# Experts' weights split beside the batches' products and kept in DRAM; hidden rows of tiles 2 to 33 turned by VectorE

## The diff under test

Beside each of the steps 8 to 135 of the dense stage one piece (128 x 512) of the experts' weights is loaded, ScalarE copies its high part, GpSimd subtracts its low part, and both are stored to `w_split` in DRAM. In the expert stage a layer's split weights come back in one DMA of 4 MB, straight into the slot of `W`. VectorE splits none of these weights any more. Instead it turns the hidden rows of tiles 2 to 33 from SBUF to SBUF, with 16 transposes of 32x32 blocks for each tile; tiles 0, 1 and 34 on keep TensorE's transposes. The copies and subtractions of the hidden rows come in two halves of the tile's tokens. The core of the diff:

```diff
+    UNIT = 512
+    UNITS = 2 * K * FE // UNIT
+    SLOTS = 4
+    SPLIT_FROM = 8
+    NQ = E * UNITS
+    HALF = P // 2
...
+    w_split = nc.dram_tensor("w_split", [E, P, EW], F32).ap()
...
-            spare = dense.enter_context(nc.sbuf_tensor("spare", [P, 4 * CH], F32R))
+            units = dense.enter_context(nc.sbuf_tensor("units", [P, SLOTS, 2 * UNIT], F32R))
...
-        h_raw = u[:].rearrange("p b n -> p (b n)")
+        h_raw = u[:].rearrange("p b n -> p (b n)").rearrange("p (k s) -> p k s", s=P)
+        h_cols = th[:].rearrange("p b n -> p (b n)").rearrange("p (k s) -> p k s", s=P)
...
+        unit = [units[:, i, :].bitcast(F32) for i in range(SLOTS)]
+        unit_lo = [units[:, i, 0:UNIT] for i in range(SLOTS)]
+        unit_hi = [units[:, i, UNIT:2 * UNIT] for i in range(SLOTS)]
+        unit_raw = [units[:, i, 0:UNIT].bitcast(F32) for i in range(SLOTS)]
+        W1 = [W[:, EW * i:EW * i + EW // 2].bitcast(F32) for i in range(2)]
+        W2 = [W[:, EW * i + EW // 2:EW * (i + 1)].bitcast(F32) for i in range(2)]
...
+        def raw_unit(q):
+            e, i = q // UNITS, q % UNITS
+            return w_experts[e, i // 2 * P:(i // 2 + 1) * P, UNIT * (i % 2):UNIT * (i % 2 + 1)]
+        def split_layer(e, layer):
+            return w_split[ds(e, 1), :, EW // 2 * layer:EW // 2 * (layer + 1)].rearrange("o p n -> (o p) n")
 
...
-            for t in range(1, B):
-                if t + 1 < B:
+            def store_unit(q):
+                sp.wait_ge(unit_lo_made, q + 1)
+                sp.dma_start(w_split[q // UNITS, :, 2 * UNIT * (q % UNITS):2 * UNIT * (q % UNITS + 1)], unit[q % SLOTS]
+                             ).then_inc(unit_stored[q % SLOTS], 16)
+            def load_unit(q):
+                if q >= SLOTS:
+                    sp.wait_ge(unit_stored[q % SLOTS], 16 * (q // SLOTS))
+                sp.dma_start(unit_raw[q % SLOTS], raw_unit(q)).then_inc(unit_loaded[q % SLOTS], 16)
+            for c in range(SPLIT_FROM - 2, FC * B + FC // 2 + 1):
+                t, f = c // FC, c % FC
+                if 0 <= c - SPLIT_FROM - 1 < NQ:
+                    store_unit(c - SPLIT_FROM - 1)
+                if 0 <= c - SPLIT_FROM + 2 < NQ:
+                    load_unit(c - SPLIT_FROM + 2)
+                if 1 <= t and f == 0 and t + 1 < B:
                     sp.wait_ge(G_done, NB * t)
                     load_state(t + 1)
-                store_rows(t - 1)
-                if t + 1 < B:
+                if 1 <= t and f == 5:
+                    store_rows(t - 1)
+                if 1 <= t and f == 6 and t + 1 < B:
                     sp.wait_ge(x2_stored, ROWS_16 * t)
                     load_xT(t + 1)
+                if 1 <= t and f == 7 and t + 1 < B:
                     sp.wait_ge(sums_done, t + 1)
                     load_x(t + 1)
 
-            sp.wait_ge(sums_done, B)
             sp.wait_ge(order_ready, 1)
 
             def expert_at(p):
                 return sp.value_load(order_i[0:1, ds(p, 1)], min_val=0, max_val=E - 1)
 
+            def load_W1(e, i):
+                sp.dma_start(W1[i], split_layer(e, 0)).then_inc(w1_loaded[i], 16)
+            def load_W2(e, i):
+                sp.dma_start(W2[i], split_layer(e, 1)).then_inc(w2_loaded[i], 16)
+            for i in range(SLOTS):
+                sp.wait_ge(unit_stored[i], 16 * (NQ // SLOTS))
             e = expert_at(0)
-            for i in range(RING - 1):
-                sp.dma_start(raw[i], expert_chunk_at(e, i)).then_inc(raw_loaded[i], 16)
-            store_rows(B - 1)
-            sp.wait_ge(x2_stored, ROWS_16 * B)
-            sp.dma_start(raw[RING - 1], expert_chunk_at(e, RING - 1)).then_inc(raw_loaded[RING - 1], 16)
-            for c in range(RING, ECH + RING):
-                sp.wait_ge(chunks_split, c - RING + 1)
-                sp.dma_start(raw[c % RING], expert_chunk_at(e, c)).then_inc(raw_loaded[c % RING], 16)
+            sp.wait_ge(h_done, FC * B)
+            load_W1(e, 0)
+            sp.wait_ge(h_done, FC * (B + 1))
+            load_W2(e, 0)
             sp.wait_ge(y_copied, NT)
             sp.wait_ge(zero_row_stored, ZERO_16)
             for i in range(SR // P):
@@ -465,18 +494,21 @@
                                  rows_last[j * NS:(j + 1) * NS, i, :]
                                  ).then_inc(x2_stored, 16)
             e = expert_at(1)
-            for c in range(ECH + RING, 2 * ECHUNKS):
-                sp.wait_ge(chunks_split, c - RING + 1)
-                if c == ECHUNKS + RING:
-                    sp.wait_ge(gathered, 16)
-                i = c % ECHUNKS
-                sp.dma_start(raw[i % RING], expert_chunk_at(e, i)).then_inc(raw_loaded[i % RING], 16)
-            with sp.Fori(2, E) as p:
+            sp.wait_ge(g_used, FC * (B + 1))
+            load_W1(e, 1)
+            load_W2(e, 1)
+            sp.wait_ge(tables_ready, 1)
+            for p in range(2, E):
+                i = p % 2
                 e = expert_at(p)
-                for i in range(ECHUNKS):
-                    sp.wait_ge(chunks_split, p * ECHUNKS + (i - RING + 1))
-                    sp.dma_start(raw[i % RING], expert_chunk_at(e, i)).then_inc(raw_loaded[i % RING], 16)
+                end = sp.value_load(ends_i[0:1, p - 2:p - 1], min_val=0, max_val=CAPT)
+                sp.wait_ge(w1_loaded[i], p // 2 * 16 + 16 * i)
+                sp.wait_ge(he_done, end + 1)
+                load_W1(e, i)
+                sp.wait_ge(w2_loaded[i], p // 2 * 16 + 16 * i)
+                sp.wait_ge(tile_done, end + 1)
+                load_W2(e, i)
...
             def he_lo_of(j):
-                pool.wait_ge(he_raw_made, j + 1)
-                nc.gpsimd.tensor_tensor(he_lo.rearrange("p k s -> p (k s)"), h_raw, he_hi.rearrange("p k s -> p (k s)"),
-                                        ALU.subtract).then_inc(he_lo_made, 1)
+                for i in range(2):
+                    cols = slice(HALF * i, HALF * (i + 1))
+                    pool.wait_ge(he_hi_made, j * 2 + (i + 1))
+                    nc.gpsimd.tensor_tensor(he_lo[:, :, cols], h_raw[:, :, cols], he_hi[:, :, cols],
+                                            ALU.subtract).then_inc(he_lo_made, 1)
+            def unit_lo_of(q):
+                pool.wait_ge(unit_hi_made, q + 1)
+                nc.gpsimd.tensor_tensor(unit_lo[q % SLOTS], unit_raw[q % SLOTS], unit_hi[q % SLOTS],
+                                        ALU.subtract).then_inc(unit_lo_made, 1)
 
...
@@ gpsimd, in the loop over c, ahead of g_lo
+                if 0 <= c - SPLIT_FROM < NQ:
+                    unit_lo_of(c - SPLIT_FROM)
...
-            def expert0_hi(chunks):
-                for i in chunks:
-                    act.wait_ge(raw_loaded[i % RING], 16 * (i // RING + 1))
-                    nc.scalar.copy(slot_hi(0, i), raw[i % RING]).then_inc(e0_hi_made, 1)
+            def unit_hi_of(q):
+                act.wait_ge(unit_loaded[q % SLOTS], 16 * (q // SLOTS + 1))
+                nc.scalar.copy(unit_hi[q % SLOTS], unit_raw[q % SLOTS]).then_inc(unit_hi_made, 1)
 
...
-            def relu(j):
+            def relu(j, after_dve=False):
                 act.wait_ge(he_done, j + 2)
+                if after_dve:
+                    act.wait_ge(he_half_turned, j * 2 - 2)
                 nc.scalar.activation(h_rows.rearrange("p (b n) -> p b n", b=2), PHE, ACT.Relu).then_inc(relu_done, 1)
 
-            def he_copies(j, first=False):
-                act.wait_ge(he_turned, j + 1)
-                if not first:
-                    act.wait_ge(he_lo_made, j)
-                nc.scalar.copy(he_hi, PHT).then_inc(he_hi_made, 1)
-                nc.scalar.copy(h_raw.rearrange("p (k s) -> p k s", k=KE), PHT).then_inc(he_raw_made, 1)
+            def he_copies_of_PE(j, n):
+                act.wait_ge(he_turned, n)
+                if n > 1:
+                    act.wait_ge(he_lo_made, j * 2)
+                for i in range(2):
+                    cols = slice(HALF * i, HALF * (i + 1))
+                    nc.scalar.copy(h_raw[:, :, cols], PHT[:, :, cols]).then_inc(he_raw_copied, 1)
+                    act.wait_ge(he_raw_copied, n * 2 + (i - 1))
+                    nc.scalar.copy(he_hi[:, :, cols], PHT[:, :, cols]).then_inc(he_hi_made, 1)
+            def he_copies(j):
+                for i in range(2):
+                    cols = slice(HALF * i, HALF * (i + 1))
+                    act.wait_ge(he_half_turned, j * 2 + (i - 1))
+                    if i == 0:
+                        act.wait_ge(tile_done, j + 1)
+                    nc.scalar.copy(he_hi[:, :, cols], h_raw[:, :, cols]).then_inc(he_hi_made, 1)
 
...
@@ scalar, at the end of step c; then the expert tiles
+                if 0 <= c - SPLIT_FROM < NQ:
+                    unit_hi_of(c - SPLIT_FROM)
...
+            def expert_tile(j, turned_by_PE=False):
+                relu(j, after_dve=not turned_by_PE)
                 xe_copies(j + 1)
                 load_take(j + 2)
                 load_put(j - 1)
```

(117 more changed lines are left out.)

2 lines of the change are left out of this document (removed).

## What the kernel has to compute

```python
def _attn_ref(x, state):                      # x 8x8x512x64, state 8x8x32x64
    scores = scale * np.matmul(x, state.transpose(0, 1, 3, 2))
    ...                                       # softmax a over the 32 states
    xread = np.matmul(a, state)
    scores2 = scale * np.matmul(state, x.transpose(0, 1, 3, 2))
    ...                                       # softmax a2 over the 512 tokens
    sread = np.matmul(a2, x)
    return np.concatenate([xread, sread], axis=2)

def _moe_ref(x, w_in, w_out):                 # 4608 tokens, 512 -> 2048 -> 512
    h = x @ w_in
    return (h - np.tanh(h)) @ w_out

def _moe2_ref(x, w_gate, w1, w2):             # 8 experts, 512 -> 1024 -> 512
    logits = x @ w_gate
    expert_idx = np.argmax(logits, axis=1)
    ...                                       # gate_w: softmax prob of the chosen expert
    for e in range(E):
        mask = expert_idx == e
        h = np.maximum(x[mask] @ w1[e], 0.0)
        out[mask] = gate_w[mask, None] * (h @ w2[e])
    return out
```

## Where the time went without the edit

| | |
|---|---|
| time, median of 3 runs | 1168.12 us (1165.23 to 1169.73) |
| the profiled execution | 1165.36 us |
| its span in the profile | 1163.6 us |
| TensorE (PE) busy | 1147.0 us, 99% |
| VectorE (DVE) busy | 702.6 us, 60% |
| ScalarE (ACT) busy | 650.9 us, 56% |
| GpSimd (POOL) busy | 522.3 us, 45% |
| HBM read, written | 70.21 MB, 20.02 MB |

### Profiler output for the unedited kernel

The page is one execution under the profiler, slowest core; times in us unless marked ns, Lnnn a source line. Parts: engine busy times, 40 slices in busy tenths (PEclk is TensorE's granted clock), DMA queues, the critical chain, the costliest instruction groups (busy, mean ns, idle before and its releaser), DMA issues.

```text
span 1163.6 us, 19863 instructions
## 1 busy us (share of the span) xinstructions
PE 1147.0 (99%) x6494; PEld 912.0 (78%) x6495; DVE 702.6 (60%) x949; ACT 650.9 (56%) x1139; POOL 522.3 (45%) x384
## 2 busy tenths in 40 slices
PE   7999999999999999999999999999999999999997
PEld 5777777777777777777778877888888888888886
DVE  6897887979888788788876676000605041391400
ACT  5777766776767767676655643333343333333432
POOL 5552334443344334433433445444545454554544
PEclk9999999999999999999999999999999999999999
DMA  9400303003012030030110436111524232362311
GB/s 337 138 1 1 112 1 93 20 2 111 1 39 74 1 110 3 12 99 1 38 55 14 132 100 199 36 45 45 161 70 139 80 128 91 117 219 82 98 36 43
DMA packets 54401, 89.72 MB, mean 77 GB/s; under 512 B 16833, under 2 KB 34883, under 8 KB 53317
## 3 DMA queue, kind: packets, MB, share of 16 engines
q1 hardware_dynamic: 35140, 68.76, 18.3%
q0 software_dynamic: 7568, 20.03, 5.1%
q10 hardware_dynamic: 11632, 0.15, 0.5%
HBM read 70.21 MB, written 20.02 MB: 78 GB/s over the span
## 4 chain that ended last, share of the span: by engine, by line
PE 95%; DVE 3%; ACT 1%; issue 1%; DMA 0%; POOL 0%; DVEq 0%; POOLq 0%; ACTq 0%
PE ps L1222 90%; PE ps L1521 3%; PE ps L1303 1%; DVE u L1073 1%; PE ps L1252 1%; DVE u L1075 0%; DVE u L1070 0%; DMA sT<-in_state_cols 0%; ACT u L707 0%; ACT u L704 0%; POOL g_lo L616 0%; ACT big L708 0%; DVE r L956 0%; DVE xx L892 0%; DVE order L1098 0%
## 5 line engine op out<-in xcount | busy, mean ns | idle before, releaser
L1222 PE MATMUL ps<-W,A 128*128 (+1 forms) x1872 | 447.0, 394 | 1.9 <-ACT A L752 1.3
L1222 PEld LDWEIGHTS ps<-W,A 128*128 128x128 f32 x1872 | 345.5, 188 | 71.7 <-issue 2.6
L616 POOL TENSOR_TENSOR g_lo<-u,g_hi 128x512 fp32r<-128x512 f32 (+1 forms) x144 | 178.5, 1240 | 381.8 <-PE ps L1222 270.1
L1222 PE MATMUL ps<-g_hi,wout 128*128 128x512 f32 x1024 | 338.0, 391 | 0.4 <-POOL g_lo L616 0.4
L1222 PEld LDWEIGHTS ps<-g_hi,wout 128*128 128x128 f32 x1024 | 192.2, 188 | 42.3 <-POOL g_lo L616 1.4
L1073 DVE COPY_PREDICATED u<-big,th 128x512 f32<-128x512 uint8 (+1 forms) x144 | 204.3, 1419 | 23.0 <-DVE u L1070 22.9
L1222 PE MATMUL ps<-A,G 128*128 128x512 f32 (+1 forms) x774 | 204.6, 399 | 6.2 <-DVE u L1075 5.1
L1222 PE MATMUL ps<-g_lo,wout 128*128 128x512 f32 x512 | 199.3, 389 | 0.0
L1222 PEld LDWEIGHTS ps<-A,G 128*128 128x128 f32 x774 | 138.7, 188 | 67.7 <-issue 32.8
L1059 DVE CAST W<-xn 128x1024 fp32r<-128x1024 f32 x28 | 21.5, 767 | 269.3 <-PE ps L1222 269.1
L704 ACT ACTIVATE u<-ps 128x512 f32<-128x512 f32 (+1 forms) x144 | 83.3, 579 | 136.0 <-PE ps L1222 120.5
(11 more groups left out here) (187 smaller groups left out, 1153.8 us busy)
## 6 DMA issues: line engine op xcount, KB each, us to landing
xn<-in_w_experts SPq DMA_DIRECT2D x32, 512.0 KB, 3.8
xr<-in_x_cols SPq DMA_DIRECT2D x16, 512.0 KB, 4.2
xn<-in_x_rows SPq DMA_DIRECT2D x8, 1024.0 KB, 7.2
x_rows<-xr SPq DMA_DIRECT2D x32, 256.0 KB, 4.2
sp<-in_w_experts SPq DMA_DIRECT2D x16, 512.0 KB, 3.9
xr<-in_w_experts SPq DMA_DIRECT2D x16, 512.0 KB, 4.4
win<-in_w_in SPq DMA_DIRECT2D x4, 1024.0 KB, 12.0
Araw<-in_w_out SPq DMA_DIRECT2D x6, 512.0 KB, 7.5
```

What stands on the lines that cost most here:

```text
L616: nc.gpsimd.tensor_tensor(g_lo[:, c % GR, 0:n], u[:, c % 2, 0:n], g_hi[:, c % GR, 0:n], ALU.subtract).then_inc(g_lo_made, 1)
L1222: return nc.tensor.matmul(o, l, r, start=start, stop=stop)
```

## A guess before measuring

TensorE was taken to bound the kernel from end to end. From 1168.1 us, 25.3 us of transposes went and 8 us of waits (6 + 1 + 1) came: 1151 us, range 1139 to 1173 us.

## Timing with the edit

New time over old: 1.073, so slower.

The changed kernel takes 1252.57 us (1249.18 to 1254.84), the kernel before 1166.67 us in the same series: a ratio of 1.073, 95% interval 1.069 to 1.077. It is 86 us slower where 17 us less was forecast.

What follows compares the result with a forecast made beforehand.

Steps and rivals of the forecast that it cites:

- 1 us for the weights' return: Dense stage: 1 us of waits allowed where the first split weights, 4 MB a layer, come back from DRAM.
- the path of the hidden rows: Expert tiles: rows turned 7.6 us after the first layer, split by about 9, wanted after 11.4; stays off TensorE's path.
- The gain: Expert stage: 32 tiles lose TensorE's transposes of hidden rows, 0.79 us each, 25.3 us in all.
- The dense stage cost 35 us, not 6: Dense stage: added ScalarE and GpSimd work fits on average; 6 us of waits allowed over eight batches.
- The other side that was named: Dense stage: GpSimd's doubled work slows VectorE 6%; with ScalarE's burst 32 us, about 1175 us; slower by over 0.5%: 0.11.
- A small term: Last tile: its copies now come in four pieces, for which 1 us was allowed.

## Review

### Why the prediction was wrong

**The main cause.** The kernel was forecast at 1151 us and took 1252.6 us. 55 of the 89 us by which the profiled span grew were lost in the expert tiles, because the experts' weights, which come back from DRAM in DMAs of 4 MB, hold up the small transfers on which each tile depends. A tile needs a 1 KB table load and then a gather by it. In quiet that chain takes 7.4 us of an 11.4 us tile, from the turn of the rows (808.30 us in one such tile) over the issue of the gather (812.36 us) to its landing 3.3 us later. Beside a weight load, which lasts 12.7 us, one table load took 11.4 us where it took 1.7 us in quiet, and TensorE waited 58.3 us in all for gathered rows, where it had not waited at all. Three edits show it. The same bytes in packets of 4 KB and not 32 KB, still in one DMA a layer, cut that wait to 26.0 us and the time to 1220.8 us. With the weights in pieces of 512 KB (packets of 4 KB as well), two in flight, it was 1.5 us and the time 1207.3 us. With 4 KB packets and the table load issued a tile earlier (and, in the dense stage, a batch's turned rows stored and the input `x_cols` of a later one loaded within step 5) it was 10.0 us and the time 1179.7 us.

**The step that failed: 1 us for the weights' return.** The prediction saw that a new wait of TensorE would move the end. It followed the path of the hidden rows, relu, VectorE's turn, copies, found it off TensorE's, and this held: 436 ns a transpose (forecast 410), 7.0 us a tile (6.6). It did not ask what else shares the DMA engines with a weight load that had grown from 512 KB to 4 MB at a time and from 4 MB to 8 MB an expert. The price put on the weights' return was 1 us, for the first expert's alone. TensorE did not wait for the weights themselves; it waited the 58.3 us for gathered rows beside their loads, a term that the sum did not have.

**A second missing term, the clock.** In the kernel before the granted clock was 1.00 in the tiles (0.99 in their last 87 us). In the changed one it was 0.57 to 0.93 in 20 us stretches that hold waits of 5 to 16 us, and 1.00 in quiet ones; behind seven such waits the next 48 matmuls took 12.3 to 13.5 us in place of 11.16, 12 us in all. That is most of the 16 us by which TensorE's matmuls and transposes became slower in the tiles.

**The gain was sized about right.** 32 transposed tiles at 0.79 us were forecast as 25.3 us. A quiet tile gained 0.89 us (12.25 to 11.36), 28.5 us for 32. Given back to TensorE, in a kernel with weight loads in pieces of 512 KB, two in flight, the turns cost 23.7 us.

**The dense stage cost 35 us, not 6.** The forecast added ScalarE's and GpSimd's time to what they had, and found that it fits. With the engines' work alone the dense stage ended 13 us later than without the pieces; with the pieces' DMA alone, 17 us later, for which the prediction had no term at all. SyncE issues the weight pieces, the stores of the turned rows and the loads of `x_cols`, an input of TensorE's scores, in one order: in one batch `x_cols` was issued 11.3 us after the rows were ready, where it had been 6.4 us, and TensorE waited 14.0 us for it over the stage. Putting it first only moved the wait to the pieces, for which ScalarE then waited 30.5 us, and the kernel was 11 us slower.

**The other side that was named did not happen as named.** It was to be VectorE slowed by GpSimd's added work, at 1175 us. VectorE's predicated copies took 1543 ns in a stretch of the dense stage, against 1525 before (1458 against 1419 over the whole span), its other operations on `u` 692 and 678 ns, against 692 and 679. The added work did cost 13 us, but not by slower operations of VectorE, and the DMA of the pieces cost more.

**A small term.** The last tile's copies in four pieces cost TensorE 2.6 us in place of 1.3, the 1 us forecast.

**What stays open.** Packets of 2 KB were no better than 4 KB (26.8 and 24.7 us of waits), and three pieces in flight no better than four (21.9 and 22.8 us), while two took the wait away. So part of the small transfers' delay beside a busy weight load follows neither the packet size nor, from three pieces up, the bytes in flight; which part of the path makes it was not found.

### What to carry to other kernels

Where a change adds or enlarges transfers, list the small dependent ones that run beside them, and compare the slack of their chain with the length of the new transfer, not with its share of the bandwidth: here 4 us of slack met 12.7 us, at a mean DMA share of 41% in the tiles. Then take links out of the chain by issuing them a step earlier, and keep the rows of large transfers short in DRAM (4 KB in place of 32 KB took 32 us off this kernel). When one queue issues for several customers, an added one delays the others, and a new order among them may only choose who waits, the more so if the queue itself waits ahead of an issue.

### What the runs showed of the hardware

- A 1 KB load on ScalarE's queue, issued 1.2 us behind a 4 MB load on SyncE's, landed after 11.4 us, in quiet after 1.7 us. Another issuing queue was no way past the large transfer. That agrees with the turns by packet of which the Trainium skill tells ("DMA: Bandwidth & Descriptors", section on queues, rings and completion order), if the weights' packets were 32 KB. The longest table load was 14.4 us beside weight rows of 32 KB, 6.9 us with 4 KB and 6.8 us with 2 KB; that the last two are equal the rule does not explain.
- A 4 MB load took 12.7 us with rows of 32 KB (13.3 us in another run), 13.5 to 14.2 us with 4 KB and 14.8 us with 2 KB: short rows cost the large transfer little.
- Sixteen VectorE transposes of 32 partitions by 256 elements, 436 ns each, turned 128 x 1024 hidden values from SBUF to SBUF in 7.0 us.
